# Linear attention inside a fused attention and expert kernel: decayed state by a diagonal matmul, 64x64 state tiles, other PSUM banks, key scaling on two engines

## The edit

The state keeps only the 64x64 block of each head, 128 rows by 64 columns for a pair of heads, in two copies. Its decay is now a matmul with a diagonal matrix into the bank of the increments, and ScalarE copies that bank to SBUF. `from_state` works in 64x64 tiles. In odd pairs of heads the two heads change places in the output, and the rows of the first expert weights are permuted on the host to match. The output of a pair lies in two banks of four, with both batches in each, and the scores rotate over three banks. ScalarE scales the keys of even units and DVE those of odd units, into four buffers. The mask is two instructions a unit. The scores of the next pair are made at two points of the pair. The loads of the down weights and of the probabilities, and the splits of the first weights, stand at other places, and some buffers at other addresses.

```diff
         slots = att[:, 0:8192].rearrange("p (s w n) -> p s w n", s=SLOTS, w=4)
-        tsum = att[:, 8192:10240].rearrange("p (u r n) -> p u r n", u=2, r=8)
-        masked = att[:, 10240:12288].rearrange("p (u s n) -> p u s n", u=2, s=2)
+        masked = att[:, 8192:10240].rearrange("p (u s n) -> p u s n", u=2, s=2)
+        tsum = att[:, 10240:12288].rearrange("p (u r n) -> p u r n", u=2, r=8)
         qdec = att[:, 12288:14336].rearrange("p (s a n) -> p s a n", s=4, a=PAIRS)
-        kdec = att[:, 14336:15360].rearrange("p (u n) -> p u n", u=2)
-        state = att[:, 15360:16384].rearrange("p (b a n) -> p b a n", b=BATCH, a=PAIRS)
-        qpow = att[:, 16384:16896].rearrange("p (a n) -> p a n", a=PAIRS)
-        ident = att[:, 16896:17024]
-        zeros = att[:, 17024:17152]
-        dps = att[0:UNITS, 17152:17664].rearrange("p (e n) -> p e n", e=EXPERTS)
+        kdec = att[:, 14336:16384].rearrange("p (s n) -> p s n", s=4)
+        state = att[:, 16384:17408].rearrange("p (u b a n) -> p u b a n", u=2, b=BATCH, a=PAIRS)
+        qpow = att[:, 17408:17920].rearrange("p (a n) -> p a n", a=PAIRS)
+        diag = att[:, 17920:18432].rearrange("p (a n) -> p a n", a=PAIRS)
+        ident = att[:, 18432:18560]
...
         ps = ctx.enter_context(nc.psum_tensor("ps", [P, 8, 512], F32))
-        INC_BANK, X_BANK, X_BANKS = 4, 5, 3
+        S_BANKS, INC_BANK, X_BANK, X_BANKS = 3, 3, 4, 4
...
+        def of_head(a, par):
+            at = DH * ((a + par) % 2)
+            return slice(at, at + DH)
+        def x_bank(n, a):
+            at = 256 * (n % 2) + P * (a // 2)
+            return X_BANK + 2 * (n // 2 % 2) + a % 2, slice(at, at + P)
+        def x_of(n):
+            bank = X_BANK + 2 * (n // 2 % 2)
+            return ps[:, bank:bank + 2, 256 * (n % 2):256 * (n % 2) + 256].rearrange("p o (e n) -> p e o n", e=2)
+        def tiles(ap):
...
             sp.wait_ge(s_prob, 4)
             sp.dma_start(p_scr.rearrange("e u n -> u e n"), dps).then_inc(s_pscr, 16)
             load_pair(3)
-            load_piece(0, 3)
+            load_pair(4)
             sp.wait_ge(s_pscr, 16)
             load_prob(0)
-            load_pair(4)
             load_pair(5)
+            load_piece(0, 2)
+            load_piece(0, 3)
             sp.wait_ge(s_intra, UNITS)
             load_prob(1)
...
             q_decay(2)
+            pool.wait_ge(s_id, 1)
+            pool.tensor_tensor(diag, ident.unsqueeze(1).to_broadcast([P, PAIRS, P]),
+                               qpow[:, :, P - 1:P].to_broadcast([P, PAIRS, P]), ALU.mult).then_inc(s_diag, 1)
             q_decay(3)
-            t_low(0)
             for p in range(1, BLOCKS - 1):
                 q_decay(2 * p + 2)
                 q_decay(2 * p + 3)
-                for b in range(BATCH):
-                    pool.wait_ge(s_inter, 2 * p - 1 + b)
-                    pool.tensor_tensor(state[:, b, :, :], state[:, b, :, :],
-                                       qpow[:, :, P - 1:P].to_broadcast([P, PAIRS, P]),
-                                       ALU.mult).then_inc(s_dec, 1)
-                t_low(p)
-                if p == 1:
+                t_low(p - 1)
+                if p == 2:
                     w_sums(0)
+            t_low(BLOCKS - 2)
             t_low(BLOCKS - 1)
...
             def k_decay(n):
                 s = n % SLOTS
                 act.wait_ge(s_kv[s], 16 * (n // SLOTS + 1))
-                if n >= 2:
-                    act.wait_ge(s_inc, n - 1)
+                if n >= 4:
+                    act.wait_ge(s_inc, n - 3)
                 for h in range(HEADS):
                     at = slice(DH * h, DH * (h + 1))
-                    ins = act.activation(kdec[:, n % 2, at], slots[:, s, 2, at], ACT.Copy,
+                    ins = act.activation(kdec[:, n % 4, at], slots[:, s, 2, at], ACT.Copy,
                                          scale=kpow[:, h // 2, h % 2:h % 2 + 1])
-                ins.then_inc(s_kd, 1)
-            def bank_of(n):
-                return ps[:, X_BANK + n % X_BANKS, :].rearrange("p (a n) -> p a n", a=PAIRS)
+                ins.then_inc(s_kd[0], 1)
             def x_high(p):
                 side, at = x_columns(2 * p)
-                act.wait_ge(s_intra, 2 * p + 1)
-                act.activation(xs_hi[:, side, 0:4, at], bank_of(2 * p), ACT.Copy).then_inc(s_xhi, 1)
+                b0, b1 = x_of(2 * p), x_of(2 * p + 1)
                 act.wait_ge(s_intra, 2 * p + 2)
-                act.activation(xs_hi[:, side, 4:6, at], bank_of(2 * p + 1)[:, 2:4, :], ACT.Copy).then_inc(s_xhi, 1)
+                if p >= 2:
+                    act.wait_ge(s_tlo, p - 1)
+                act.activation(tsum[:, p % 2, 4:6, :], b1[:, 0, :, :], ACT.Copy).then_inc(s_xhi, 1)
+                act.activation(tiles(xs_hi[:, side, 0:4, at]), b0, ACT.Copy).then_inc(s_xhi, 1)
+                act.activation(xs_hi[:, side, 4:6, at], b1[:, 1, :, :], ACT.Copy).then_inc(s_xhi, 1)
             def t_high(p):
                 side, at = x_columns(2 * p)
                 act.wait_ge(s_tsum, 4 * p + 4)
                 act.activation(xs_hi[:, side, 6:14, at], tsum[:, p % 2, :, :], ACT.Copy).then_inc(s_thi, 1)
+            def new_state(p):
+                act.wait_ge(s_inc, 2 * p + 2)
+                act.activation(state[:, (p + 1) % 2, :, :, :].rearrange("p b a n -> p (b a n)"),
...
             act.wait_ge(s_zeros, 1)
             act.activation(first[:, :], zeros[:, 0:1], ACT.Copy)
             act.wait_ge(s_kpow, 1)
             k_decay(0)
-            k_decay(1)
+            k_decay(2)
             for p in range(BLOCKS):
-                if p + 2 < BLOCKS:
-                    k_decay(2 * p + 2)
-                    k_decay(2 * p + 3)
+                if p + 1 < BLOCKS:
+                    new_state(p)
+                if p + 3 < BLOCKS:
+                    k_decay(2 * p + 4)
                 x_high(p)
                 t_high(p)
-                if p == 2:
-                    w1_piece(0, 0)
-                    w1_piece(0, 1)
-                if p == 3:
-                    w1_piece(0, 2)
-                if p >= 4:
-                    w2_piece(0, p - 4)
+                if 2 <= p <= 4:
+                    w1_piece(0, p - 2)
...
+                if s == 0:
+                    w2_piece(0, 0)
+                    w2_piece(0, 1)
                 if side == 0:
...
                     dve.wait_ge(s_intra, n - 1)
-                u = n % 2
-                dve.tensor_tensor(masked[:, u, :, :], ps[:, 2 * u:2 * u + 2, :],
-                                  dmask[:, :, :, :].rearrange("p s a n -> p s (a n)"),
-                                  ALU.mult).then_inc(s_mask, 1)
-            def update(p):
-                dve.wait_ge(s_inc, 2 * p + 2)
-                if p == 0:
-                    dve.wait_ge(s_clear, 1)
-                else:
-                    dve.wait_ge(s_dec, 2 * p)
-                for s in range(2):
-                    own = slice(DH * s, DH * (s + 1))
-                    st = state[own, :, :, own]
-                    up = ps[own, INC_BANK, :].rearrange("p (b a n) -> p b a n", b=BATCH, a=PAIRS)
-                    if p == 0:
-                        ins = dve.tensor_copy(st, up)
-                    else:
-                        ins = dve.tensor_tensor(st, up, st, ALU.add)
-                ins.then_inc(s_st, 1)
-            def bank_of(n):
-                return ps[:, X_BANK + n % X_BANKS, :].rearrange("p (a n) -> p a n", a=PAIRS)
+                for par in range(2):
+                    dve.tensor_tensor(masked[:, n % 2, par, :], ps[:, (2 * n + par) % S_BANKS, :],
...
+                                      dmask[:, par, :, :].rearrange("p a n -> p (a n)"),
+                                      ALU.mult).then_inc(s_mask, 1)
+            def k_decay(n):
+                s = n % SLOTS
+                dve.wait_ge(s_kv[s], 16 * (n // SLOTS + 1))
+                if n >= 4:
+                    dve.wait_ge(s_inc, n - 3)
+                dve.tensor_tensor(kdec[:, n % 4, :].rearrange("p (h n) -> p h n", h=HEADS),
+                                  slots[:, s, 2, :].rearrange("p (h n) -> p h n", h=HEADS),
+                                  kpow[:, :, :].rearrange("p a s -> p (a s)").unsqueeze(2).to_broadcast([P, HEADS, DH]),
+                                  ALU.mult).then_inc(s_kd[1], 1)
             def x_parts(p):
                 side, at = x_columns(2 * p)
-                b0, b1 = bank_of(2 * p), bank_of(2 * p + 1)
+                b0, b1 = x_of(2 * p), x_of(2 * p + 1)
                 t1, t2, t3, t4 = (tsum[:, p % 2, 2 * i:2 * i + 2, :] for i in range(4))
-                dve.wait_ge(s_xhi, 2 * p + 2)
-                if p >= 2:
-                    dve.wait_ge(s_tlo, p - 1)
-                dve.tensor_copy(t3, b1[:, 0:2, :]).then_inc(s_b12, 1)
-                dve.wait_ge(s_b12, p + 1)
-                dve.tensor_tensor(t1, t3, b0[:, 0:2, :], ALU.subtract).then_inc(s_tsum, 1)
```

(149 more changed lines are left out.)

## The computation

```python
# q, k, v: (2 batches, 8 heads, 768, 64); lam: one decay per head
for b in range(nb):
    intra = einsum('bhic,bhjc->bhij', qb, kb) * Dmask
    intra = einsum('bhij,bhjd->bhid', intra, vb)
    inter = einsum('bhid,bhde->bhie', qb * lam_pow, kv_state)
    out[block] = intra + inter
    kv_state = lam_block * kv_state + einsum('bhsd,bhse->bhde', kb * rev_pow, vb)
x = attention output as (1536, 512)
for e in range(4):
    out += p[:, e:e + 1] * (maximum(x @ w1[e], 0) @ w2[e])
h = out @ w_in
return (h * cos(h)) @ w_out
```

## Where the time went without the edit

| what | us |
|---|---|
| median of 3 runs | 873.19 (872.16 to 873.93) |
| profiled execution | 872.91 |
| its span in the trace | 871.1 |
| PE busy (matmul) | 835.8, 96% |
| DVE busy | 592.4, 68% |
| ScalarE (ACT) busy | 296.9, 34% |
| GpSimd (POOL) busy | 240.9, 28% |

### One profiled run, no edit

The page is one execution under the profiler, slowest core; times in us unless marked ns, Lnnn a source line. Parts: engine busy times, 40 slices in busy tenths (PEclk is TensorE's granted clock), DMA queues, the critical chain, the costliest instruction groups (busy, mean ns, idle before and its releaser), DMA issues.

```text
span 871.1 us, 12034 instructions
## 1 busy us (share of the span) xinstructions
PE 835.8 (96%) x4676; PEld 774.9 (89%) x4676; DVE 592.4 (68%) x1028; ACT 296.9 (34%) x581; POOL 240.9 (28%) x239
## 2 busy tenths in 40 slices
PE   6776899999999999999999999999999999999998
PEld 5766799999999999999999999998788888888886
DVE  6476676666766766766666667665877777777776
ACT  4541322222222221222222222225645545444542
POOL 2743544243243243234334334237000000000000
PEclk9867899999999999999999999999999999999999
DMA  9721210112111102111111011110110110110003
GB/s 328 246 95 33 89 37 25 37 37 71 32 33 37 37 25 73 36 33 32 35 36 37 25 37 37 27 36 13 37 37 24 37 37 25 36 32 31 1 0 145
DMA packets 19868, 44.87 MB, mean 52 GB/s; under 512 B 2344, under 2 KB 2392, under 8 KB 19812
## 3 DMA queue, kind: packets, MB, share of 16 engines
q1 hardware_dynamic: 19812, 44.10, 15.7%
HBM read 40.93 MB, written 3.17 MB: 51 GB/s over the span
## 4 chain that ended last, share of the span: by engine, by line
PE 88%; DVE 3%; POOL 3%; issue 2%; ACT 2%; DMA 1%; SPq 0%; DVEq 0%; POOLq 0%
PE ps L867 31%; PE ps L846 26%; PE ps L937 15%; PE ps L918 14%; DMA att<-att_in 1%; POOL att L313 1%; PE ps L812 1%; POOL att L344 1%; POOL x_lo L319 1%; ACT x_hi L435 0%; ACT att L418 0%; POOL h_lo L364 0%; PE ps L770 0%; DVE temps L740 0%; DVE att L547 0%
## 5 line engine op out<-in xcount | busy, mean ns | idle before, releaser
L364 POOL TENSOR_TENSOR h_lo<-temps,h_hi 128x384 fp32r<-128x384 f32 x128 | 135.7, 1060 | 314.6 <-ACT h_hi L461 314.6
L645 DVE TENSOR_TENSOR y<-ps,y 128x384 f32<-128x384 f32 x240 | 133.3, 555 | 110.2 <-PE ps L867 110.2
L461 ACT ACTIVATE h_hi<-temps 128x384 fp32r<-128x384 f32 x128 | 67.3, 526 | 379.1 <-DVE temps L659 379.1
L867 PE MATMUL ps<-h_hi,w_hi 128*128 128x384 f32 x512 | 174.7, 341 | 1.7 <-POOL h_lo L364 1.3
L867 PE MATMUL ps<-h_hi,w_lo 128*128 128x384 f32 x512 | 173.4, 339 | 0.0
L867 PE MATMUL ps<-h_lo,w_hi 128*128 128x384 f32 x512 | 172.8, 337 | 0.0
L846 PE MATMUL ps<-x_hi,w_hi 128*128 128x384 f32 x448 | 151.3, 338 | 3.0 <-DVE temps L669 1.3
L846 PE MATMUL ps<-x_lo,w_hi 128*128 128x384 f32 x448 | 151.6, 338 | 0.0
L846 PE MATMUL ps<-x_hi,w_lo 128*128 128x384 f32 x448 | 151.5, 338 | 0.0
L867 PEld LDWEIGHTS ps<-h_hi,w_hi 128*128 128x128 f32 x512 | 96.1, 188 | 6.4 <-issue 5.0
L867 PEld LDWEIGHTS ps<-h_lo,w_hi 128*128 128x128 f32 x512 | 96.2, 188 | 0.0
(11 more groups left out here) (81 smaller groups left out, 1156.0 us busy)
## 6 DMA issues: line engine op xcount, KB each, us to landing
w_raw<-w_in SPq DMA_DIRECT2D x96, 256.0 KB, 2.6
att<-att_in SPq DMA_DIRECT2D x24, 512.0 KB, 7.8
temps<-p_scr SPq DMA_DIRECT2D x4, 768.0 KB, 4.6
out<-y SPq DMA_DIRECT2D x12, 256.0 KB, 2.0
att<-dp_in SPq DMA_DIRECT2D x1, 24.0 KB
p_scr<-att SPq DMA_DIRECT2D x1, 24.0 KB
lam<-lam_in SPq DMA_DIRECT2D x1, 6.0 KB, 1.8
```

What stands on the lines that cost most here:

```text
L364: pool.tensor_tensor(hs_lo[:, s % 2, f, at], r_ring[:, n % R_RING, :], f32(hs_hi[:, s % 2, f, at]), ALU.subtract).then_inc(s_hlo, 1)
L461: act.activation(hs_hi[:, s % 2, f, CT * b:CT * (b + 1)], r_ring[:, n % R_RING, :], ACT.Copy).then_inc(s_hhi, 1)
L645: dve.tensor_tensor(at, from_bank, at, ALU.add).then_inc(s_y, 1)
L867: mm = pe.matmul(ps[:, DOWN_BANK + g % DOWN_BANKS, 0:CT], ww[:, s // SIDES % 2, f, at], hh[:, s % 2, f, tokens], start=(f == 0 and n == 0) ...
```

## Measured

Run time went down by 1.1%.

The changed kernel takes 863.35 us (median of 4 runs, 862.32 to 864.60) against 873.34 us for the kernel before (4 runs). The ratio is 0.9888 with a 95% interval of 0.9868 to 0.9908: about 10 us faster. The profiled execution has a span of 860.5 us, against 871.1.

A forecast was written before the change was run, and what follows sets the result against it. The prediction took PE to bound attention once the chain was shortened: five pairs at 10.6 us instead of 13.1, 53 us against 65.3, 12 less, part taken back by the clock; 861 us, range 853 to 868.

The forecast's parts named there:

- a chain of GpSimd's query scaling and decay, the state update, the sums and the mask: Attention, per pair: waits go through GpSimd's query scaling and decay, DVE's update and splits, the mask, then PE.
- The diagonal matmul removes 2.05 us and the update 1.39 us a pair from the path: Attention: GpSimd decay (2.05 us a pair) and DVE update (1.39 us) go; a diagonal matmul of about 1.0 us comes.
- Making the scores between the two from-scores groups hides the mask: Attention: next scores are made between the two from-scores groups, so the mask no longer ends a wait; no separate size.
- What is left is PE, 9.8 to 11.3 us a pair: Attention: PE's from-state, decay, increments, from-scores and scores remain; DVE, ScalarE and GpSimd stay near 6 us each.
- The clock: Granted clock, 0.50 to 0.84 in the windows shown, may not rise, which takes back part of the 12 us.
- The start of the count: Attention: counted from the first pair's end at 18.5 us to the last from-scores end at 83.8, 65.3 us for five pairs.
- The down-weight splits in the first expert steps are worth a microsecond either way: First expert step: two down-weight splits leave the hand-over but fall on DVE; about a microsecond either way.
- 64x64 tiles one after another, so that it ends slower: Attention: serial tiles at half clock plus diagonal matmuls push PE's pair beyond 13 us, about 876 us total; slower 0.04.
- Everything behind 100 us stays as it is: Stages after 100 us: no change in time expected.

The follow-up runs named there:

- a later kernel: Changed kernel with 128 bytes of padding, ScalarE's high parts of x put before the key scaling that waits for a load: 840.52 us, ratio 0.9632.

## Review

### Why the prediction came true, and where it was wrong

The forecast was 861 us with a range of 853 to 868, and the kernel took 863.35. Size and sign hold; much of the reasoning does not, and that the total came out is in part luck: two errors of opposite sign cancelled.

- **What bounds the stage is a chain of GpSimd's query scaling and decay, the state update, the sums and the mask.** Right as far as it went, but it was read as a chain that ends on PE. It is a ring that closes without PE. GpSimd made the low part of a pair's output sums (what a rounded high part leaves over) only after ScalarE's high part of them, and the next pair's state decay stood behind it in GpSimd's queue; VectorE's state update waited for that decay, the next sums for the update, and the next high part for the sums. One turn took 12 to 15 us. The main cause of the gain is that the change makes the low parts one pair later and so cuts this ring. The kernel before with GpSimd's low parts (and the weight sums behind them) one pair later, and nothing else, took 861.5 us, and its first expert product started 13.5 us earlier. The changed kernel with the state decayed on GpSimd took 863.5 us, and with the low parts early again as well 873.6, its first product 12.2 us later. The prediction did not name this line of the diff. Not shown is what the other 2 to 4 of the 15.9 us at the front come from, and whether the diagonal matmul would have cut the ring by itself, had the low parts stayed early.
- **The diagonal matmul removes 2.05 us and the update 1.39 us a pair from the path.** With that part alone undone, and the low parts late, the kernel took 863.5 us, no change. Once the ring is cut, the decay is not on the path.
- **Making the scores between the two from-scores groups hides the mask.** It did not: PE waited for the mask for 11.0 us in the changed kernel and for 9.5 in the one before. With PE's old order the changed kernel took 862.4 us, so the order gave nothing.
- **What is left is PE, 9.8 to 11.3 us a pair, so the stage shrinks by 12 us.** The size is near, the reason is wrong. PE was not what was left: it waited 13.2 us in the stage, 11.0 for the mask and 2.2 for a load, and where nothing held it up, in a later kernel at full clock, a pair took it 7.5 us. From-state fell to 1.10 us at full clock instead of staying between 2.05 and 3.5, and from-scores, read as 3.5 us in a stretch where the granted clock was 0.50 (68 to 71 us of the trace before), is 2.1 us where it is 1.00. The clock, of which the forecast said that it might not rise, was 0.88 from 20 to 70 us, against 0.73 from 20 to 80 us before; what that alone is worth was not separated. The start of the count was misread too: 18.5 us is where ScalarE copied the first pair's output, PE had ended that pair at 11.5. PE's attention work ended at 62.9 us instead of 83.8, 20.9 us earlier. Putting ScalarE's high parts ahead of a key scaling that waits for a load brought another 6 us at the front (848.4 to 840.5 us in kernels with padding).
- **The down-weight splits in the first expert steps are worth a microsecond either way.** Right in size: the first two expert steps took 31.5 us instead of 30.7. What had no price in the forecast is the split of the last up weights, which VectorE made between two pairs' sums and for which PE waited 5.0 us; so of the 20.9 us 15.9 reached the first product. Making these splits earlier only moved the wait to the mask and to the first expert steps (863.1 us).
- **64x64 tiles one after another, so that it ends slower.** This did not come: from-state took 1.10 us at full clock in twice as many tiles, and 1.77 to 1.98 in stretches of lower clock.
- **Everything behind 100 us stays as it is.** This is the step that failed outright. The change splits the up-weight arrays and moves them from byte 87168 to 116480 and 130816 of a partition. That is 128 bytes off the residue modulo 256 (what is left of the start byte when it is divided by 256) of the x buffers they are multiplied with, and each such matmul got 1.6 to 1.7% slower. Expert steps 2 to 31 and the second layer together took 4.5 us more. With half of these weights at the old address, about 2 of the 4.5 us came back. With 128 unused bytes added to the changed kernel, which make all weights and moving operands equal modulo 256, it took 848.4 us, 15 less; with other paddings of the same effect 850.4 and 850.9. By the traces, 13 us of it lie in the two later stages: 4.5 given back, and the rest mostly from the matmuls of h (the hidden values, which meet the down weights), which had been slow before the change as well.

The gain of the front was under-forecast by 4 us (15.9 against 12), and of the loss behind it, 5.3 us, only the first expert steps' 0.8 lay within what was forecast. The small miss of the total, 2 us, hides both.

### What to carry to other kernels

- Follow each engine's queue round, not only the data: when an in-order engine does the tail of item p before the head of item p+1, and the head feeds that tail through other engines, the items run at the sum of the ring whatever the busiest engine does. Moving the tail one item later cuts it, and that one line was worth 11 us in the kernel before.
- Buffers that a change only moves are part of the change. Check the residues modulo 256 bytes of weights and moving operands of the long matmul stages, and look at the spacing of matmuls in a stage that should be identical.
- Read the duration of small matmuls at the clock that they will have afterwards: 3.5 us in a stretch at half clock were 2.1 in the kernel after.

### What the runs showed of the hardware

- **Operand residues.** Matmuls of 512 columns at a granted clock of 1.00 start 0.2267 us apart when weights and moving operands are all equal modulo 256 bytes and 0.233 when they are 128 bytes apart; of 384 columns 0.1733 to 0.1743 and 0.176 to 0.177. Matched groups that alternate with unmatched ones, as in the kernel before, had 0.2294 at 512 columns. The Trainium skill, page "TensorE: Matmul & The Clock Gate", section "Back-to-back issue gap", gives for 512 columns 216 ns isolated or about 131 ns sustained, and no dependence on addresses. This trace agrees with neither: the best here is 227 ns.
- **Small tiles.** 32 matmul instructions of 64x64 tiles with 128 columns took 1.10 us, as long as 16 of 64x128 (1.09) or 8 of 128x128 (1.09), all at a granted clock of 1.00: each halving of the tile let twice as many instructions through in the same time.
- **VectorE beside GpSimd.** The same key scaling (two inputs in SBUF) took 0.68 us with GpSimd idle and 1.73 us while GpSimd scaled queries:

```profile
10.32 0.68 DVE L580 TENSOR_TENSOR att<-att,kpow 128x512 f32<-128x512 f32 x1
...
18.81 2.94 POOL L335 TENSOR_TENSOR att<-att 128x512 f32<-128x512 f32 x2 [3.61 <-DMA att<-att_in]
18.89 1.73 DVE L580 TENSOR_TENSOR att<-att,kpow 128x512 f32<-128x512 f32 x1
```

The Trainium skill, page "GPSIMD Engine Reference", section "Specifications", says that GpSimd's SBUF interfaces are shared with VectorE, with contention for VectorE instructions with two SBUF inputs. The trace of the changed kernel agrees. Its weight splits, which also read two inputs from SBUF, show the same: 128x256 took 0.41 us at 78.8 us, with GpSimd idle, and 2.38 at 55.7, while GpSimd made a low part from 55.40 to 57.76; 128x1024 took 1.21 and 2.53 us. So a split on VectorE can hold up the mask behind it by about 2 us.
